# Regrouping the attention units of the later head pairs between the expert products of a fused attention and expert kernel

**Profiler page.** The page is one execution under the profiler, slowest core; times in us unless marked ns, Lnnn a source line. Parts: engine busy times, 40 slices in busy tenths (PEclk is TensorE's granted clock), DMA queues, the critical chain, the costliest instruction groups (busy, mean ns, idle before and its releaser), DMA issues.

```text
span 931.3 us, 13095 instructions
## 1 busy us (share of the span) xinstructions
PE 925.2 (99%) x5130; PEld 786.2 (84%) x5130; DVE 419.4 (45%) x800; ACT 379.5 (41%) x870; POOL 170.4 (18%) x182
## 2 busy tenths in 40 slices
PE   8999999999999999999999999999999999999998
PEld 7988888888888888888889988888888888888898
DVE  6866666656656555542233532242224222422322
ACT  6856655545446454432236732232223222322322
POOL 2666564212122110000007820000000000000000
PEclk9999999999999999999999999999999999999999
DMA  8634341221112110010004600010001000100000
GB/s 263 197 93 128 114 132 40 64 64 39 42 48 64 46 44 14 1 46 1 1 1 136 180 3 1 1 46 1 1 0 46 1 1 0 46 1 1 15 31 24
DMA packets 44254, 46.01 MB, mean 49 GB/s; under 512 B 25120, under 2 KB 25760, under 8 KB 44192
## 3 DMA queue, kind: packets, MB, share of 16 engines
q1 hardware_dynamic: 43680, 44.42, 16.3%
q10 hardware_dynamic: 512, 0.75, 0.2%
HBM read 40.44 MB, written 4.72 MB: 48 GB/s over the span
## 4 chain that ended last, share of the span: by engine, by line
PE 98%; DVE 1%; ACT 0%; DMA 0%; issue 0%; SPq 0%
PE acc L680 14%; PE acc L682 14%; PE acc L681 14%; PE hid L654 11%; PE hid L630 11%; PE hid L655 11%; PE att L654 4%; PE att L630 4%; PE att L655 4%; PE att L567 3%; PE att L529 3%; PE att L551 1%; PE acc L529 1%; PE att L581 1%; PE att L515 1%; PE att L612 1%
## 5 line engine op out<-in xcount | busy, mean ns | idle before, releaser
L680 PE MATMUL acc<-g_hi,w_out_hi 128*128 128x512 f32 (+1 forms) x640 | 237.7, 371 | 0.1
L682 PE MATMUL acc<-g_hi,w_out_lo 128*128 128x512 f32 (+1 forms) x640 | 235.9, 369 | 0.0
L681 PE MATMUL acc<-g_lo,w_out_hi 128*128 128x512 f32 (+1 forms) x640 | 235.6, 368 | 0.0
L654 PE MATMUL hid<-x_hi,w_in_hi 128*128 128x512 f32 (+1 forms) x476 | 179.0, 376 | 0.1
L655 PE MATMUL hid<-x_hi,w_in_lo 128*128 128x512 f32 (+1 forms) x476 | 175.2, 368 | 0.0
L630 PE MATMUL hid<-x_lo,w_in_hi 128*128 128x512 f32 (+1 forms) x476 | 175.2, 369 | 0.0
L1077 DVE TENSOR_TENSOR g_lo<-R,g_hi 128x512 fp32r<-128x512 f32 (+1 forms) x160 | 108.1, 675 | 82.8 <-ACT g_hi L826 82.5
L682 PEld LDWEIGHTS acc<-g_hi,w_out_lo 128*128 128x128 f32 x640 | 120.7, 189 | 20.4
L680 PEld LDWEIGHTS acc<-g_hi,w_out_hi 128*128 128x128 f32 x640 | 120.7, 189 | 19.2 <-issue 0.5
L681 PEld LDWEIGHTS acc<-g_lo,w_out_hi 128*128 128x128 f32 x640 | 120.8, 189 | 19.0
L826 ACT ACTIVATE g_hi<-R 128x512 fp32r<-128x512 f32 (+1 forms) x160 | 94.8, 592 | 84.9 <-DVE R L1072 52.6
(11 more groups left out here) (165 smaller groups left out, 1097.9 us busy)
## 6 DMA issues: line engine op xcount, KB each, us to landing
X<-w_in SPq DMA_DIRECT2D x16, 256.0 KB, 2.7
X<-w_out SPq DMA_DIRECT2D x16, 256.0 KB, 3.0
out_t<-X SPq DMA_DIRECT2D x16, 256.0 KB, 2.2
rows<-q_n SPq DMA_DIRECT2D x13, 288.0 KB, 3.1
rows<-k_n SPq DMA_DIRECT2D x13, 288.0 KB, 3.0
v_rows<-v_n SPq DMA_DIRECT2D x14, 256.0 KB, 3.4
q_cols<-q_t SPq DMA_DIRECT2D x11, 256.0 KB, 2.5
k_cols<-k_t SPq DMA_DIRECT2D x11, 256.0 KB, 2.8
```

What stands on the lines that cost most here:

```text
L654: nc.tensor.matmul(bank, w_hi[0][:, at], x_hi[:, k, x0:x0 + t], start=(k == 0), stop=False)
L680: nc.tensor.matmul(bank, w_hi[1][:, at], g_hi[:, g, 0:t], start=(s == 0), stop=False)
L681: nc.tensor.matmul(bank, w_hi[1][:, at], g_lo[:, g, 0:t], start=False, stop=False)
L682: last = nc.tensor.matmul(bank, w_lo[1][:, at], g_hi[:, g, 0:t], start=False, stop=(s == J - 1))
```

**Old kernel.**

| what | us |
|---|---|
| median of 3 runs (932.06 to 933.27) | 932.91 |
| the profiled execution: its own time | 933.21 |
| the profiled execution: its span | 931.3 |
| TensorE matmul busy | 925.2 (99%) |
| VectorE busy | 419.4 (45%) |
| ScalarE busy | 379.5 (41%) |
| start to start of two expert products of 512 columns, nothing between | 0.23 |
| one turn unit on TensorE (four transposes) | 0.44 |
| the tail unit on TensorE (from 305.03 to the next weight load at 305.47) | 0.44 |
| ScalarE's copy of a turned head; VectorE's low part of it | 0.60; 0.69 |
| VectorE's low part of the gated block | 0.68 |
| VectorE's `keep`: from its start to the end of the last state operation (323.77 to 324.85) | 1.08 |
| ScalarE's high part of the gated block, in the step of `kv` (323.05 to 323.68) | 0.63 |
| the first numerator of `nd0` in the slot behind it starts at | 326.40 |

**Task.**

```python
def phi(x):
    h = einsum('bhsd,md->bhsm', x, omega) - sum(x * x, -1) / 2
    return exp(h - max(h, -1)) / sqrt(m)
q_p, k_p = phi(q * scale), phi(k * scale)
kv, z = einsum('bhsm,bhsd->bhmd', k_p, v), sum(k_p, axis=2)
attn = einsum('bhsm,bhmd->bhsd', q_p, kv) / (einsum('bhsm,bhm->bhs', q_p, z) + 1e-6)
x = attn.reshape(2304, 512)
h = x @ w_in;   x = (h * clip(h + 3, 0, 6) / 6) @ w_out
h = x @ w_in2;  out = (h * sigmoid(1.702 * h)) @ w_out2
```

**Change tried.** The units of a later pair are put into other slots: `tail` stands ahead of `q` in slot 0, `turn0` ahead of `k` in slot 2, `turn1` ahead of `kv` in slot 5; slots 3 and 4 become empty. VectorE and ScalarE still take `q`'s statistics and exponentials ahead of `tail`'s, so the waits on projections count TensorE's new order (`products_to`). VectorE does `keep` (the copies of `kv`'s sums and tails out of their bank) behind the low part of the gated block, no longer ahead of it.

```diff
-UNITS = (("q", "tail"), (), ("k",), ("turn0",), ("turn1",), ("kv",), ("nd0",), ("nd1",))
+UNITS = (("tail", "q"), (), ("turn0", "k"), (), (), ("turn1", "kv"), ("nd0",), ("nd1",))
...
+        def products_to(a, u):
+            return 3 * a + ("tail", "q", "k").index(u) + 1 if a >= LEAD else units_to(a, u)
...
 # TensorE, projection(a, u)
-                pe.wait_ge(load_cols[in_set_b(a)][KQ if u == "q" else KK], cols_to(a))
+                if u != "k":
+                    pe.wait_ge(load_cols[in_set_b(a)][KQ], cols_to(a))
+                if u != "q":
+                    pe.wait_ge(load_cols[in_set_b(a)][KK], cols_to(a))
...
 # ScalarE, step n: what is done between gate(n) and high(n), and behind high(n)
                 for a, what in now:
-                    if what in ("nd0", "nd1"):
+                    if what in ("nd0", "nd1", "turn0", "turn1"):
                         attend(a, what)
...
                 for a, what in now:
-                    if what not in ("nd0", "nd1"):
+                    if what not in ("nd0", "nd1", "turn0", "turn1"):
                         attend(a, what)
...
 # VectorE, maxima(a, u) and the same wait ahead of maximum(a + 2, "k", 0)
-                dve.wait_ge(proj_done, units_to(a, u))
+                dve.wait_ge(proj_done, products_to(a, u))
...
 # VectorE, step n
                 for a, what in now:
                     if what == "nd0":
                         normalise(a, 0)
-                    else:
+                    elif what != "kv":
                         attend(a, what)
                 low(n)
+                for a, what in now:
+                    if what == "kv":
+                        attend(a, what)
```

More of the change, by code:

```diff
@@ L1117, in _ @@
                 statistics(a + 2, "q")
-                dve.wait_ge(proj_done, units_to(a + 2, "k"))
+                dve.wait_ge(proj_done, products_to(a + 2, "k"))
                 maximum(a + 2, "k", 0)
```

**Effect.** The edit cost 1.9% of the run time.

The changed kernel takes 950.85 us (median of 5 runs, 949.1 to 951.65) against 932.91 us: 1.0191 times the time before, 95% interval 1.0179 to 1.0202. It is slower by 17.9 us, where 12.4 us were forecast, and lies just beyond the range of 938 to 950. The profiled execution spans 948.5 us. All ratios and intervals of this document leave out two slow executions, one of 5280.62 us of the kernel with turn0 behind k, and one of 1153.03 us, at a granted clock of 0.752, of the kernel with q ahead of tail.

What follows compares the result with a forecast made beforehand. The prediction took TensorE to bound the kernel (98% of the chain of waits). It summed 932.9 - 2.7 (breaks saved) + 7.6 (nine pairs' waits) + 7.5 (two chunk-end waits) = 945.3 us, predicting 945, range 938 to 950.

Steps and rivals of the forecast that it cites:

- The wait of a pair within a chunk: turn0 on TensorE waits for tail's exponentials: 0.85 us a pair in nine pairs, a cost of 7.6 us.
- The one way that the forecast saw to a time no slower: turn0's wait is absorbed and each break saved gives back 0.3 us: about 929 us; chance of faster by over 0.2%: 0.06.
- The wait at a chunk's end: turn0 on TensorE waits while the next chunk's split stands ahead of tail's maximum: 3.7 us in two pairs, 7.5 us together.
- the gain of two breaks fewer: On TensorE, two breaks between kinds of work fewer in each of eleven pairs: about 0.25 us a pair, 2.7 us gained.
- The other 0.1 us, ahead of a projection: Part of a break's cost on TensorE: another 0.1 us said to stand ahead of a projection, besides about 0.1 behind a turn unit.
- The later keep: VectorE's keep behind the gated low part costs nothing: it ends near 326.1 at the latest, before the first numerator at about 326.7.

**Why the prediction was right about the way and short by 5.5 us.**

The main cause of the slower time is one place: the transposes of the first head's query features (turn0) now stand ahead of the key projections (k), in a slot that TensorE reaches before the exponentials of the tail (the last 64 tokens) have read the bank that the transposes write. With that unit alone put one slot behind k again, the kernel took 933.5 us, 1.0004 times the time before (0.9994 to 1.0013), though all other parts of the change stayed. The trace of the changed kernel shows 14.4 us of TensorE's idle time in eleven waits of these transposes for these exponentials, and none before.

The forecast named this wait and both of its sizes, and it went wrong in two terms of its sum. It put nothing for TensorE's clock behind the long stops, which cost 2.9 us, and it put 2.7 us for gaps between kinds of work that would be saved, where 0.06 to 0.08 us a pair came, under 1 us in all. Point by point:

- The wait of a pair within a chunk was forecast at 0.85 us: 0.3 from the order, 0.1 for the open weight load, and 0.43 because the query projections (q) end later behind tail's. It is 0.86 us in six pairs. With q put ahead of tail again it fell by 0.44 us, so that part of the chain is tested too. The one way that the forecast saw to a time no slower, that this wait would be absorbed, did not come about in any pair.
- In the first three pairs the waits were 0.97, 1.26 and 1.27 us. That is 0.95 us in all beyond the forecast. In the second and third, VectorE's small operation ahead of q's bias ends together with a GpSimd operation (the last section) and took 0.57 and 0.58 us instead of 0.17. With q first again it took 1.02 us and ended no earlier, and TensorE's idle time there stayed at 1.12 and 1.11 us. In the first, the same operation on the tail's maxima took 0.23 us instead of 0.16. This is read from the traces; GpSimd's work was not moved to test it.
- The wait at a chunk's end was forecast at 3.7 us for two pairs, since the split of the next chunk's input into high and low parts stands ahead of tail's maximum on VectorE. It is 3.75 us. With tail's statistics ahead of the split it became an ordinary wait and the kernel took 944.75 us, though a quarter of the gain (2 of 8 us) was lost to a gated block that was then late.
- The term that was missing: after a stop of 3.6 us TensorE did turn0 and k at 1.2 GHz, 1.39 and 1.47 us longer. With the stops filled by products that compute nothing of use, the kernel took 948.15 us, 2.7 us less. The forecast let TensorE stand still for 3.7 us and then go on at the rate of the rows before, which had no such stop.
- The term that was mis-sized: the gain of two breaks fewer (gaps between kinds of work), forecast at 0.25 us a pair and 2.7 us in all. In a pair within a chunk it is 0.06 us by the kernel with turn0 behind k (29.55 against 29.61 us), and about 0.08 us in the changed kernel (0.86 of wait, 0.78 of longer pair). The misreading was of two expert products 0.32 us apart behind the transposes. The timelines show it, first of the kernel before and then of the kernel after:

```profile
229.15 0.60 PE L551 MATMUL att<-ident,q_phi 128*128 128x128 f32 x4
229.50 0.48 PE L654 MATMUL hid<-x_hi,w_in_hi 128*128 128x512 f32 x1
229.82 0.39 PE L655 MATMUL hid<-x_hi,w_in_lo 128*128 128x512 f32 x1
```

```profile
240.57 0.60 PE L558 MATMUL att<-ident,q_phi 128*128 128x128 f32 x4
241.00 0.27 PE L566 MATMUL att<-ident,q_tail_phi 128*128 128x128 f32 x1
241.11 0.39 PE L571 MATMUL att<-v_rows,k_phi 128*128 128x130 f32 x2
```

Followed by an expert product, the transposes seem to end after 0.35 us, and the product takes 0.32 us instead of 0.23; followed by another small unit, they take 0.43 us. The two sums, 0.67 us and 0.43 + 0.23 us, are the same, so the extra 0.09 us belongs to the transposes themselves. Taken from an expert product before to an expert product behind, the two orders cost the same: turn1 (the second head's transposes) and kv (the sums over tokens) take 2.58 us apart and 2.57 us together (less the two gaps of 0.23 us). The other 0.1 us, ahead of a projection, is not saved either: behind turn0 the projections of k start 0.56 us after it (230.62 and 231.18 in the kernel after), where another small unit starts 0.43 us behind transposes.

- The later keep (VectorE's copies of kv's sums out of their bank) was forecast to cost nothing, since it ends before the first numerator is due. The numerators have no wait in the eleven pairs, and the kernel with turn0 alone put back, which kept this part, took the time of before.

The sum: the waits cost 16.2 us (3.50 in the first three pairs, 5.16 in six, 7.50 in two), 1.1 more than forecast, and the clock 2.9 us, for which nothing was forecast. Pair by pair the kernel lost 17.6 us, so 1.4 us were gained, where 2.7 were forecast. About 0.7 of that 1.4 is the 0.08 us in each of the nine other pairs. Most of the rest is no gain of the kind that was forecast: at the two chunk's ends the kernel before lost 0.3 us each because its next expert weights waited for the gated block, and the changed kernel does not. Together 12.4 + 1.1 + 2.9 + 1.3 = 17.7 us; the medians of the runs are 17.9 us apart, with executions of the changed kernel between 949.1 and 951.65 us. The forecast was 5.5 us short; its range allowed 5.

**What to carry to other kernels.**

Before a unit is moved earlier on the engine that bounds the kernel, look up in the trace when the last reader of the bank that it writes is done, in every kind of step: here the same move cost 0.86 us in an ordinary step and 3.75 us in a step where another engine had a block of work ahead. When a forecast contains a stop of TensorE as long as the 3.6 us here, it needs a term for the clock behind it (here 1.4 us each time). And what a break between kinds of work costs is read over the whole unit and its neighbours, from an ordinary product before to an ordinary product behind, not from one gap.

**What the runs showed of the hardware.**

The granted clock fell to 1.2 GHz only behind the stops of 3.6 us, while the waits of turn0 of 0.26 to 1.15 us left it at 2.4 GHz. It came back after about 3.1 us of work in the kernel after. In the kernel with q ahead of tail it was still at 0.50 at 174 us, 5.5 us after the work began again at 168.5, and from 174.75 on it was 1.00. The Trainium skill, page "TensorE: Matmul & The Clock Gate", section "HAM oscillation — how this bites in real kernels", says that a long idle gap between matmuls throws the clock back to half; this trace agrees, with 0.50 to 0.54 behind both stops.

A small VectorE operation of 128x8 elements, usually 0.17 us, took up to 1.02 us in the first pairs. The timeline of the kernel before, GpSimd's square of a row block beside VectorE:

```profile
98.50 1.15 POOL L445 TENSOR_TENSOR rows<-rows 128x576 f32<-128x576 f32 x1
98.65 1.02 DVE L947 SCALAR_TENSOR_TENSOR h_max<-row_max,half_norm 128x8 f32<-128x8 f32 x1
99.70 0.17 DVE L950 SCALAR_TENSOR_TENSOR bias<-h_max,half_norm 128x8 f32<-128x8 f32 x1
```

It ends with the GpSimd operation, at 99.67 against 99.65. In the kernel after, q's maximum ends 0.34 us later (98.89 against 98.55) and GpSimd's operation starts 0.11 us earlier. The same VectorE operation is then shorter by 0.45 us and ends at 99.56, again with GpSimd's at 99.54:

```profile
98.39 1.15 POOL L449 TENSOR_TENSOR rows<-rows 128x576 f32<-128x576 f32 x1
98.99 0.57 DVE L954 SCALAR_TENSOR_TENSOR h_max<-row_max,half_norm 128x8 f32<-128x8 f32 x1
```

The Trainium skill, page "SBUF — State Buffer", section "SBUF: two separate sides", says that a VectorE operation with two operands in that memory and a GpSimd operation that reads it lock each other out for a whole instruction. These rows agree; the VectorE operation reads two such tiles. In a forecast its end is better taken as a fixed point in time, set by the GpSimd operation, than worked out from a duration.
